# Slot dispatch of a soft mixture of experts done batch by batch inside attention, with a running maximum

### What does this kernel compute?

```python
x = attention(q, k, v)                      # 4 batches x 768 tokens, 8 heads x 64 -> (3072, 512)
logits = x @ phi                            # (3072, 32)
d = np.exp(logits - logits.max(0))
d /= d.sum(0) + 1e-9
slot_input = (d.T @ x).reshape(8, 4, 512)   # every slot sums over all 3072 tokens
for e in range(8):
    slot_out[e] = np.maximum(slot_input[e] @ w1[e], 0) @ w2[e]
c = np.exp(logits - logits.max(1)); c /= c.sum(1) + 1e-9
y = c @ slot_out                            # (3072, 512)
out = np.maximum(y @ w_in, 0) ** 2 @ w_out  # w_in (512, 2048), w_out (2048, 512)
```

### What does the change do?

- For each pair of heads the logit shares are made once, by slots: phi is the stationary operand, three products of 256 tokens each stand in three column groups of TensorE, and VectorE adds the 96 by 256 result to log_t. x_t has four buffers for that.
- After each batch VectorE forms the batch's maximum and a running one, each row (a slot in one of three groups) by itself; ScalarE makes the exponentials and the factor that rescales what was gathered. Both logits and exponentials are transposed back to tokens, and the batch's dispatch (6 products of 512 columns, in two halves of 256 within attention) is added to slot_acc. For batches 0 to 2 these pieces ride in `to_tokens` and `copy_nat` of the next batch; for the last they follow attention, with a last alignment of the three groups' maxima and sums.
- x_nat keeps two batches. The space freed takes w1_c, and win_c is split in two pieces; w1_c and one piece are loaded during attention (k = 2 and 4), the other near its end.
- The loops over batches of all four engines and of the loads are written out instead of run by the hardware loop.

```diff
...
         assert cursor[REG_A] >= 3 * 16384
-        x_t = at(REG_A, "x_t", [P, 2, 2 * P])
+        x_t = at(REG_A, "x_t", [P, 4, 2 * P])
...
 
-        x_nat = at(REG_C, "x_nat", [P, NT, D])
-        w1_c = at(REG_C, "w1_c", [P, DC, FE], start=0)
-        win_c = at(REG_C, "win_c", [P, DC // 2, FF])
-        comb_parts = at(REG_C, "comb_parts", [P, 2, TILES, 4, SLOTS], F32R)
+        x_nat = at(REG_C, "x_nat", [P, 2 * TILES, D])
+        w1_c = at(REG_C, "w1_c", [P, DC, FE])
+        win_c = [at(REG_C, "win_c2", [P, FF]), at(REG_C, "win_c3", [P, FF], start=0)]
+        comb_parts = at(REG_C, "comb_parts", [P, 2, TILES, 4, SLOTS], F32R, start=12288)
...
 
 
-        MAX_STEP = 5
+        MAX_STEP, EXP_STEP = 3, 4
+        LOG_BACK, DISP_BACK, SLOT_HALF = 1, 3, (4, 6)
+        X_LAST = TILES * (LAST % 2) if windowed else 0
...
+
+            win_v = w_in.rearrange("(c p) f -> p c f", p=P)
+
+            def load_win(c):
+                sp.dma_start(win_c[c - 2][:, :], win_v[:, c, :]).then_inc(win_in, 16)
 
             def load_v(k, n):
                 sp.dma_start(qkv_s[n][:, V_AT:QKV_W], qkv[k * 2 + n, :, V_AT:QKV_W]).then_inc(v_in[n], 16)
...
-                with sp.Fori(1, BATCH * PAIRS // 2) as k:
+                for k in range(1, BATCH * PAIRS // 2):
                     for n in range(2):
                         sp.wait_ge(scores_ready, k * TILES + (TILES // 2) * (n - 1))
                         load_qk(k, n)
                         sp.wait_ge(pv_done, k * (2 * TILES) + (2 + TILES * (n - 1)))
                         load_v(k, n)
+                    if k == 2:
+                        sp.dma_start(w1_c[:, :, :], w1_v[4]).then_inc(w1_c_in, 16)
+                    elif k == 4:
+                        load_win(2)
             else:
...
             load_w2(2, 4, 6)
             if windowed:
+                sp.wait_ge(nat_ready, LAST * STEPS + (SLOT_HALF[1] + 1))
+                load_win(3)
                 sp.wait_ge(scores_ready, BATCH * STEPS)
             load_w2(2, 6, 8)
             load_w2(3, 0, 2)
             sp.wait_ge(pv_done, 2 + BATCH * UNITS)
             load_w2(3, 2, 8)
 
-            win_v = w_in.rearrange("(c p) f -> p c f", p=P)
             sp.dma_start(win_a[:, :, :], win_v[:, 0:DC // 2, :]).then_inc(win_in, 16)
-            sp.wait_ge(mid_pe, pe_at["col_sum"])
-            sp.dma_start(win_c[:, :, :], win_v[:, DC // 2:DC, :]).then_inc(win_in, 16)
-            sp.wait_ge(mid_pe, pe_at["slot_in"])
-            sp.dma_start(w1_c[:, :, :], w1_v[4]).then_inc(w1_c_in, 16)
+            if not windowed:
+                sp.wait_ge(mid_pe, pe_at["slot_in"])
+                load_win(3)
 
...
                 for s in range(STEPS):
                     normalise(0, s)
-                with pool.Fori(1, BATCH) as b:
+                for b in range(1, BATCH):
...
-                    dve.tensor_copy(x_t[:, v % 2, :], XT[:, 0:2 * P]).then_inc(xt_copied, 1)
+                    dve.tensor_copy(x_t[:, v % 4, :], XT[:, 0:2 * P]).then_inc(xt_copied, 1)
 
                 def copy_nat(b, v):
 
                     p, i0 = divmod(2 * v, TILES)
+                    at_x = TILES * (b % 2) + i0
                     dve.wait_ge(nat_ready, b * STEPS + (v + 1))
-                    dve.tensor_copy(x_nat[:, bass.ds(b * TILES + i0, 2), p * P:(p + 1) * P],
-                                    NAT[:, 0:2 * P].rearrange("p (t n) -> p t n", t=2))
-                    share = NAT[:, 2 * P:2 * P + 2 * SLOTS].rearrange("p (t s) -> p t s", t=2)
-                    lg = logits[:, bass.ds(b * TILES + i0, 2), :]
-                    if p == 0:
-                        last = dve.tensor_copy(lg, share)
-                    else:
-                        last = dve.tensor_tensor(lg, lg, share, ALU.add)
+                    last = dve.tensor_copy(x_nat[:, at_x:at_x + 2, p * P:(p + 1) * P],
+                                           NAT[:, 0:2 * P].rearrange("p (t n) -> p t n", t=2))
+                    if v % GRP == GRP - 1:
+                        last = add_share(b, p)
+                    if b > 0 and v == LOG_BACK:
+                        last = copy_logits(b - 1, SHARE)
+                    elif b > 0 and v == DISP_BACK:
+                        last = copy_disp(SHARE)
+                    elif b > 0 and v in SLOT_HALF:
+                        n = SLOT_HALF.index(v)
+                        if n == 0:
+                            add_sums(b - 1)
+                        last = add_slots(SHARE, slice(n * 2 * P, (n + 1) * 2 * P))
                     last.then_inc(nat_copied, 1)
 
-            def token_maxima(b):
+            def add_share(b, p):
+                if p == 0:
+                    if not (isinstance(b, int) and b == 0):
+                        dve.wait_ge(disp_exped, b * 2)
+                        dve.sem_inc(waits_over, 1)
+                    return dve.tensor_copy(log_t[SG, :], SHARE[SG, :])
+                return dve.tensor_tensor(log_t[SG, :], log_t[SG, :], SHARE[SG, :], ALU.add)
+
+            def copy_logits(b, back):
+                tiles = logits[:, bass.ds(b * TILES, TILES), :]
+                return dve.tensor_copy(tiles.rearrange("p (g t) s -> p t g s", t=2),
+                                       back[:, 0:2 * GS].rearrange("p (t g s) -> p t g s", t=2, g=GRP))
+
+            def copy_disp(back):
+                return dve.tensor_copy(disp[:, :, :], back[:, 0:2 * GS].rearrange("p (t n) -> p t n", t=2))
+
+            def add_slots(part, cols):
+                return dve.scalar_tensor_tensor(slot_acc[SG, cols], slot_acc[SG, cols], rescale, part[SG, :], ALU.mult, ALU.add)
+
+            def slot_maxima(b):
 
                 dve.wait_ge(nat_copied, b * NAT_PER_BATCH + (1 + NAT_PER_BATCH))
                 dve.sem_inc(waits_over, 1)
-                dve.tensor_reduce(batch_max[:, :], logits[:, bass.ds(b * TILES, TILES), :].rearrange("p t s -> p s t"), axis=AX.X, op=ALU.max).then_inc(maxed, 1)
-                dve.wait_ge(maxed, b * 2 + 2)
-                return dve.tensor_tensor(run_max[:, :], run_max[:, :], batch_max[:, :], ALU.max)
+                dve.tensor_reduce(bat_max, log_t[SG, :], axis=AX.X, op=ALU.max).then_inc(maxed, 1)
+                dve.wait_ge(maxed, b * 4 + 1)
+                dve.scalar_tensor_tensor(new_neg, bat_max, -1.0, run_neg, ALU.mult, ALU.min).then_inc(maxed, 1)
+                dve.wait_ge(maxed, b * 4 + 2)
+                dve.tensor_tensor(shift, new_neg, run_neg, ALU.subtract).then_inc(maxed, 1)
+                dve.wait_ge(maxed, b * 4 + 3)
+                dve.tensor_copy(run_neg, new_neg).then_inc(maxed, 1)
+
+            def add_sums(b):
+
+                dve.wait_ge(disp_exped, b * 2 + 2)
+                dve.sem_inc(waits_over, 1)
+                dve.scalar_tensor_tensor(run_sum, run_sum, rescale, bat_sum, ALU.mult, ALU.add).then_inc(sums_run, 1)
...
                     if prev and s == MAX_STEP:
-                        token_maxima(b - 1).then_inc(maxed, 1)
+                        slot_maxima(b - 1)
...
-                with dve.Fori(1, BATCH) as b:
+                for b in range(1, BATCH):
                     for s in range(STEPS):
                         step(b, s, True)
...
             S2 = sem("s2_own")
             count[0] = 0
-            mark(token_maxima(LAST), "tiles_max")
-            dve.tensor_reduce(fold[:, :], ident[:, :].rearrange("p (g s) -> p s g", g=4), axis=AX.X, op=ALU.add)
+            slot_maxima(LAST)
+            dve.wait_ge(iotas, 6)
+            own(dve.tensor_reduce(fold[:, :], ident[:, :].rearrange("p (g s) -> p s g", g=4), axis=AX.X, op=ALU.add), S2)
+            own(dve.tensor_copy(fold3[:, :, :], fold[:, :].unsqueeze(1).broadcast_to([P, GRP, SLOTS])), S2)
             pe("max_t")
-            dve.wait_ge(iotas, 6)
-            own(dve.tensor_reduce(small[0:SLOTS, 0:1], bank[0][0:SLOTS, 0:P], axis=AX.X, op=ALU.max), S2)
-            mark(dve.tensor_scalar(diag_max[0:SLOTS, :], ident[0:SLOTS, 0:SLOTS], small[0:SLOTS, 0:1], None, ALU.mult), "diag")
+            own(dve.tensor_reduce(neg_row[0:1, 0, :], bank[1][0:1, 0:GS].rearrange("p (g s) -> p s g", g=GRP), axis=AX.X, op=ALU.min), S2)
+            mark(dve.tensor_copy(neg_row[0:1, 1:GRP, :], neg_row[0:1, 0:1, :].broadcast_to([1, GRP - 1, SLOTS])), "max_row")
+            pe("disp_back")
+            mark(copy_disp(bank[2]), "disp")
             pe("max_b")
-            own(dve.tensor_copy(col_max[:, :], bank[1][:, 0:SLOTS]), S2)
-            for n in range(2):
-                tiles = slice(n * NT // 2, (n + 1) * NT // 2)
-                mark(dve.tensor_tensor(disp[:, tiles, :], logits[:, tiles, :],
-                                       col_max[:, :].unsqueeze(1).broadcast_to([P, NT // 2, SLOTS]), ALU.subtract), f"shift_{n}")
-            dve.wait_ge(mid_act, act_at["disp_1"])
-            own(dve.tensor_reduce(d_sum[:, :], disp[:, :, :].rearrange("p t s -> p s t"), axis=AX.X, op=ALU.add), S2)
```

(183 more changed lines are left out.)

27 lines of the change are left out of this document (16 added, 11 removed).

### What did one profiled run look like?

One profiled execution on the slowest core, in us unless ns is written; L12 is line 12 of the kernel. 1 busy time (PEld: TensorE's weight loads), 2 busy tenths in 40 slices (PEclk: granted clock), 3 DMA queues, 4 the chain that ended last, 5 costly groups with the idle time before them and its releaser, 6 DMA issues.

```text
span 540.9 us, 12906 instructions
## 1 busy us (share of the span) xinstructions
PE 501.3 (93%) x4291; PEld 425.6 (79%) x4291; DVE 364.0 (67%) x1035; ACT 344.0 (64%) x747; POOL 94.4 (17%) x222
## 2 busy tenths in 40 slices
PE   2799999999999969777899999999999999999997
PEld 1577777878887732232478999999999999999997
DVE  5676676667667644220699897776877768777783
ACT  1777777877787711000599987766777677767750
POOL 1444444445444502230000000000000000000000
PEclk9999999999999978969999999999999999999999
DMA  6699974564455468999600101101101001011011
GB/s 249 220 391 409 401 271 133 162 194 169 131 157 179 175 273 315 376 387 387 245 0 1 40 2 40 41 0 39 39 0 39 3 35 39 0 39 39 0 39 40
DMA packets 25996, 77.05 MB, mean 142 GB/s; under 512 B 2416, under 2 KB 2416, under 8 KB 23408
## 3 DMA queue, kind: packets, MB, share of 16 engines
q1 hardware_dynamic: 21776, 64.10, 32.8%
q10 hardware_dynamic: 4192, 12.58, 6.2%
HBM read 70.39 MB, written 6.29 MB: 142 GB/s over the span
## 4 chain that ended last, share of the span: by engine, by line
PE 72%; DVE 7%; ACT 6%; issue 5%; POOL 5%; DMA 4%; ACTq 0%; DVEq 0%; SPq 0%; POOLq 0%
PE bank L1364 14%; PE bank L1365 14%; PE bank L1366 14%; PE bank L1105 5%; POOL probs L402 5%; PE bank L1116 5%; ACT probs L888 4%; PE bank L1336 4%; PE bank L1270 3%; DMA wo_raw<-w_out_dram 3%; PE bank L1148 2%; PE bank L1131 2%; DVE probs L489 1%; PE bank L1146 1%; PE bank L1290 1%
## 5 line engine op out<-in xcount | busy, mean ns | idle before, releaser
L888 ACT ACTIVATE probs<-probs,nmax 128x232 f32<-128x232 f32 (+1 forms) x192 | 88.6, 463 | 50.6 <-DVE nmax L489 50.6
L402 POOL TENSOR_SCALAR probs<-probs,rden 128x232 f32<-128x232 f32 (+1 forms) x192 | 82.5, 448 | 104.2 <-DVE rden L498 104.2
L1364 PE MATMUL bank<-t_hi,s_hi 128*128 128x256 f32 x352 | 99.2, 282 | 0.0
L1365 PE MATMUL bank<-t_lo,s_hi 128*128 128x256 f32 x352 | 99.1, 282 | 0.0
L1366 PE MATMUL bank<-t_hi,s_lo 128*128 128x256 f32 x352 | 99.0, 281 | 0.0
L489 DVE CUSTOM_DVE_ANT_0 probs<-bank,bias 128x232 f32<-128x232 f32 (+1 forms) x192 | 61.7, 378 | 12.7 <-PE bank L1105 10.9
L990 ACT ACTIVATE g_s<-bank 128x1024 f32<-128x1024 f32 x48 | 49.0, 1022 | 31.5 <-PE bank L1336 31.4
L1019 ACT ACTIVATE s_hi<-s 128x512 fp32r<-128x512 f32 x88 | 55.0, 626 | 19.8 <-DVE s L823 15.5
L1364 PEld LDWEIGHTS bank<-t_hi,s_hi 128*128 128x128 f32 x352 | 66.6, 189 | 0.0
L1366 PEld LDWEIGHTS bank<-t_hi,s_lo 128*128 128x128 f32 x352 | 66.5, 189 | 0.0
L1365 PEld LDWEIGHTS bank<-t_lo,s_hi 128*128 128x128 f32 x352 | 66.5, 189 | 0.0
(11 more groups left out here) (174 smaller groups left out, 1024.4 us busy)
## 6 DMA issues: line engine op xcount, KB each, us to landing
qkv_s<-qkv_dram SPq DMA_DIRECT2D x16, 1028.0 KB, 5.9
qkv_s<-qkv_dram SPq DMA_DIRECT2D x16, 704.0 KB, 4.2
w_s<-w_dram ACTq DMA_DIRECT2D x5, 2048.0 KB, 12.9
w_s<-w_dram SPq DMA_DIRECT2D x6, 1024.0 KB, 12.1
out_dram<-o_stage SPq DMA_DIRECT2D x24, 256.0 KB, 2.0
w_a<-w_dram SPq DMA_DIRECT2D x9, 512.0 KB, 10.4
wo_raw<-w_out_dram SPq DMA_DIRECT2D x4, 1024.0 KB, 14.5
w_pre<-w_dram ACTq DMA_DIRECT2D x1, 2048.0 KB, 18.6
```

The lines of the kernel that those rows point to most:

```text
L402: last = pool.tensor_scalar(probs[:, v % 2, m, a, 0:w], probs[:, v % 2, m, a, 0:w], rden[:, v % 2, m, a:a + 1], 1.0, ALU.mult, ALU.mult)
L888: act.activation(probs[:, v % 2, m, a, 0:w], probs[:, v % 2, m, a, 0:w], ACT.Exp, bias=nmax[:, v % 2, m, a:a + 1], scale=-1.0, accum_out=d ...
L1364: pe.matmul(OUT[n], hi, W_HI[n](at_f), start=(c == 0 and f == 0 and n in (0, 2, 4, 5)), stop=False, skip_group_check=True)
L1365: pe.matmul(OUT[n], hi, W_LO[n](at_f), start=False, stop=False, skip_group_check=True)
```

### How fast was the old version?

| what | value |
|---|---|
| median of three runs | 542.19 us |
| the profiled execution: time, span | 542.75 us, 540.9 us |
| PE / DVE / ACT / POOL busy | 501.3 / 364.0 / 344.0 / 94.4 us |
| attention with its start | 0 to 194 us |
| from the last copy of x to the slots' inputs | 194 to 208 us |
| experts and combine, loads of w1, w2, w_out | 208 to 263 us |
| the two-layer product | 263 to 541 us |
| HBM read, written | 70.39 MB, 6.29 MB |

### Did it help?

The kernel now needs 0.51% less time.

| | before | after |
|---|---|---|
| median | 542.17 us (8 runs, 541.17 to 543.07) | 539.31 us (8 runs, 538.53 to 541.03) |
| ratio, 95% interval | | 0.9949 (0.9938 to 0.996) |
| the profiled execution: time, span | 542.75 us, 540.9 us | 538.73 us, 536.7 us |

What follows compares the result with a forecast made beforehand. It took TensorE in attention, a dispatch chain after it, then DMA at 388 GB/s as bounds. From 542.2 us it took 5 for loads, 5 for the middle and 1 net in attention: 531 us, 80% range 524 to 539.

Steps and rivals of the forecast that it cites:

- What bounds the kernel: Attention: TensorE on the chain about half of each step; 194 to 208 us: one dispatch chain; to 262.7 us: DMA at 388 GB/s.
- The logit shares made by slots: In attention, shares of 0.37 us in two of three steps give way to about 0.45 us a pair: 7 us gained.
- The pieces of the softmax: In attention, three batches' transposes back and half dispatches cost 8 us of TensorE, two thirds on chain; VectorE, ScalarE 1 us more a batch.
- The preload near 63 us: In attention, 2 MB loaded there meet the other preloads and may delay a q and k load a little; no size given.
- The middle: Chain from 194.2 to 208.2 us: only the last batch is dispatched afterwards, 14 us become about 9: 5 us gained.
- The loads taken out of the backlog behind attention: Behind attention, 4.2 MB fewer are 10.8 us at 388 GB/s, 5 us not to be had because of TensorE's marks: 5 us gained.
- The forecast's own way to the other side: Batches 1 to 3: added steps fall fully on the chain and preload stalls attention, 12 us together: 544 us; slower given 0.07.

### Why was the prediction wrong?

**The main cause.** 531 us were forecast and 539.3 us measured. The kernel before takes 539.0 us if its buffers only stand where the change puts them and the loops over batches are written out, and nothing else is changed. So a gain as large as the measured 2.9 us is there without the new algorithm, whose own gains and costs cancel: what the shorter middle, the expert stage and the shares bring is eaten in attention by the running softmax and the early load of w1_c. By the medians, leaving out the softmax gave 5.7 us (533.6 us), leaving out only TensorE's dispatch products with their addition gave 4.9 us (534.4 us), and loading w1_c later gave 2.0 us (537.3 us).

Laid beside that kernel of 539.0 us, stage by stage of the traces: attention +4.2 us (196.45 against 192.24), middle -3.5, expert stage -1.3, last stage -0.1. The medians of 5.7 and 2.0 us do not add up to the attention term, because without the softmax attention loses more by waiting for the q and k load behind w1_c (3.3 us for 1.2). Pair of heads by pair of heads the traces give: softmax +6.5 us, of which 4.0 are the dispatch and 2.5 the maxima, exponentials and their transposes; the wait for q and k behind w1_c +1.2; the rest -3.5, which is 0.18 us a pair for the shares (2.9 us over 16 pairs) and a shorter end of attention. The sum is 4.2.

- **What bounds the kernel** was read rightly: TensorE on the chain for much of attention, one chain of small steps in the middle, DMA at 388 GB/s behind it.
- **The logit shares made by slots were to gain 7 us. This step failed by 4.1 us.** A pair of heads loses 0.37 us twice from the chain and gets the new shares once. Forecast were 0.45 us for these; they took 0.56 us. What was removed was also multiplied too generously: 0.74 less 0.45 us is 4.6 us over 16 pairs, not 7. Measured are 0.18 us a pair, 2.9 us.
- **The pieces of the softmax** were put at 8 us of TensorE with two thirds on the chain, 5.3 us, and about 0.7 us more for VectorE and ScalarE. The traces give 6.5 us. The total nearly held. The split did not: one half of a batch's dispatch costs 0.95 us, the other 0.44 us, and the small steps 0.86 us a batch.
- **The preload near 63 us** got a warning and no number. It cost 1.2 us in the traces and 2.0 us in the medians. w1_c, 2 MB, was issued 1.9 us ahead of the next q and k load in the same queue, while ScalarE's own preloads were still under way and the DMA engines moved 407 GB/s (62.9 to 78.5 us); q and k then landed 15.6 us after their issue. The Trainium skill, "DMA: Bandwidth & Descriptors", section "Queues, rings and completion order", says that each DMA engine takes the descriptors of one queue in their order and shares its time between queues; the trace agrees, as the load behind w1_c came late. Whether the order or the load on all engines did more was not tried.
- **The middle: 5 us forecast, 3.3 measured** (3.5 against the kernel of 539.0 us). The clock was taken as full for part of the dispatch (2.6 us for two rounds), with small steps around it. With fewer products and longer gaps TensorE's granted clock stood at 0.50, the level of 1.2 GHz, from 198 to about 211.7 us; before it was back at 1.00 from 202.5 to 209 us. Two rounds took 3.9 us instead, the products behind 1.9 us. With products put into the gaps the clock stayed at 1.00 and a round took 1.06 us, which shows the cause; that kernel took 537.6 us. The Trainium skill, "TensorE: Matmul & The Clock Gate", Part 1, says that the default state is the lower clock and activity lifts it; the trace with the gaps filled agrees (1.00 from 194 to 216 us).
- **The loads taken out of the backlog behind attention: 5 us forecast, 2.0 measured** (1.3 against the kernel of 539.0 us), and with the loads moved back only 0.6 us of that went away. The step that failed is that 5 of the 10.8 us which 4.2 MB take at 388 GB/s were to be had. The queue was free earlier (3 GB/s from 208 to 213.3 us), but the next loads wait for TensorE's mark at 213.3 us, before at 213.6 us. It hardly moved, because attention had become longer by most of what the middle gained. Bytes taken from a queue that is released by marks turned into idle time of the queue.
- **The forecast's own way to the other side** (added steps in full on the chain and a stalled preload, 12 us, 544 us) named the two costs that came; they were 7.7 us by the traces.
- **What I left out of the sum** were two effects of parts of the diff that I had taken as bookkeeping. Loops written out alone gave 1.5 us; the new places of the buffers alone gave 1.5 us in the median and 1.8 us in the trace of the last stage. Without them the forecast would have missed by another 3 us: that the kernel became faster at all is luck, as far as the forecast goes.

### What carries over to other kernels?

Work moved into a loop whose chain runs through the same engine is paid for there, however idle the others look: 6 half dispatches of about 1 us cost 4.0 us, and the small steps around them, on engines with idle time, 2.5 us. The place they came from gave back 3.3 us, less than it could, because the emptier place ran at half the clock. Before moving a load ahead, ask what releases the loads behind it. If a mark does, only an earlier mark helps: with the softmax left out of attention and no load moved, the slots' inputs stood 4.0 us earlier and the second copy of wo_hi 4.7 us earlier. An experiment that leaves work out can run into another wait; here a fixed landing time hid a part of the cost, and a batch without that wait showed it. And build a control that has the change's buffer places and loop forms without its arithmetic: here it had the whole measured gain.

### What did the runs show of the hardware?

- The same products at the same granted clock (1.00 from 300 to 500 us in all three traces) ran at two paces by the place of their operands. In the last stage a stretch of 48 products of 256 columns takes 5.68 us in the kernel before (6.15 less 0.47 for the hidden ones, 118 ns each) and 5.53 us (115 ns each) with the second memory region and all behind it 1,280 bytes further, one block of weights moved with it and six small tiles elsewhere. The layout alone does it; which address, and by what mechanism, stays open. One other stretch of each turn did not change at all (4.79 and 4.78 us).
- Loops over batches written out on all engines saved 0.05 us in a quiet pair of heads and 1.5 us in all, 0.9 to 1.0 us of it in attention from its second batch on by the traces. Where the rest arises was not traced further.
- TensorE's granted clock was 0.98 from 196 to 198 us of the changed kernel, with TensorE busy for 0.78 us of these two, and 0.50 from 198 to 211 us. Against the kernel with the gaps filled this cost 1.8 us in the first expert's products alone (8.89 against 7.05 us). The kernel before pays nearly the same there (8.75 us): its clock was 1.00 to 209 us and 0.50 from 209.5 to 212 us.
